# Another order of the first weight loads, turns and v products in an attention and gated-MLP kernel

### Which function is being tuned?

```python
scores = scale * np.matmul(q_c, k_c.transpose(0, 1, 2, 4, 3))
attn = softmax(scores)                       # 64 x 64 chunks
x = np.matmul(attn, v_c)                     # (8, 576, 512) in all
...
h = np.maximum(x @ w_in, 0.0)                # w_in 512 x 1024
u, v = (h[..., :d_ff // 2], h[..., d_ff // 2:])
v_n = (v - mu) / np.sqrt(var + 1e-06)
v_s = np.einsum('ts,bsd->btd', w_spatial, v_n) + b_spatial[None, :, None]
gated = u * v_s
return (gated @ w_out).astype(np.float32)
...
```

### What was edited?

The steps of two ticks stand in another order: v 0 comes ahead of scores 3, and v 1 ends tick 3 in place of tick 4. The v half of w_in is loaded right after the first queries and keys, the u half after those of tile 3 and the values of tile 2. The two v weight splits are done together after tile 0's softmax, the two u splits after tile 3's, with none after tiles 1 and 2. The turns of tiles 0 to 3 write the bank that the first u product will use, and wait for the copy of the turn before them instead of for x.

```diff
@@ tick_steps
         stages = [stages[n] for n in (1, 3, 4, 2, 0, 5, 6, 7)]
+        if k == 3:
+            return [("values", 1), ("v", 0), ("scores", 3), ("turn", 2), ("exp", 3), ("norm", 0), ("normalise", 3), ("v", 1)]
+        if k == 4:
+            return [("scores", 4), ("values", 2), ("exp", 4), ("turn", 3), ("normalise", 4)]
...
+def turn_bank(t):
+
+    return projection_bank("u_ahead", 0) if t <= GT else 6
...
@@ SyncE
             load_qk(0, 0)
-            load_qk(0, 1)
-            load_v(0, 0)
             for half in (1, 0):
                 cols = slice(half * DM, (half + 1) * DM)
                 sp.dma_start(wi_raw[:, :, cols], w_in[:, :, cols]).then_inc(weights_landed[1 - half], 16)
-                load_qk(0, 3 - half)
-                load_v(0, 2 - half)
+                if half:
+                    load_qk(0, 1)
+                    load_v(0, 0)
+                    load_qk(0, 2)
+                    load_v(0, 1)
+                    load_qk(0, 3)
+                    load_v(0, 2)
...
@@ GpSimd (ScalarE has the same with round_weight)
                 if step == "normalise":
-                    split_weight(a)
+                    for n in {0: (0, 1), 1: (), 2: (), 3: (2, 3)}.get(a, (a,)):
+                        split_weight(n)
...
@@ ScalarE, turn
-                        nc.scalar.copy(pt_sb[:], ps[:, 6]).then_inc(turn_copied, 1)
+                        nc.scalar.copy(pt_sb[:], ps[:, turn_bank(t)]).then_inc(turn_copied, 1)
...
@@ TensorE, turn
-                    if n > 0:
+                    bank = turn_bank(t)
+                    if bank == 6:
                         pe.wait_ge(x_lo, n)
+                    elif n > 0:
+                        pe.wait_ge(turn_copied, n)
...
@@ TensorE, u_ahead
                         if k == 0:
                             pe.wait_ge(weights_ready, U_SPLIT)
+                            if pair == 0:
+                                pe.wait_ge(turn_copied, GT + 1)
```

More of the change, by code:

```diff
@@ L1085, in _ @@
                 if step == "normalise":
-                    round_weight(a)
+                    for n in {0: (0, 1), 1: (), 2: (), 3: (2, 3)}.get(a, (a,)):
+                        round_weight(n)
             with act.Fori(0, PAIRS - 1) as i:
@@ L1363, in attention @@
                     pe.wait_ge(probs_done, n + 1)
-                    if n > 0:
+                    bank = turn_bank(t)
+                    if bank == 6:
                         pe.wait_ge(x_lo, n)
+                    elif n > 0:
+                        pe.wait_ge(turn_copied, n)
                     for h in range(KC):
-                        last = nc.tensor.transpose(ps[:, 6, h * P:(h + 1) * P],
+                        last = nc.tensor.transpose(ps[:, bank, h * P:(h + 1) * P],
                                                    p_sb[:, t % 2, h].rearrange("p e k -> p (e k)"), ident[:])
```

### Where does the old version spend its time?

How to read it: one execution, slowest core, us unless ns; L and a number is a source line. 1 busy time by engine, 2 the same in 40 slices (tenths; PEclk the granted TensorE clock), 3 DMA queues, 4 the chain that set the end, 5 groups by cost and what they waited for, 6 DMA issues and landing times.

```text
span 1290.8 us, 25083 instructions
## 1 busy us (share of the span) xinstructions
PE 1268.1 (98%) x9572; PEld 1136.2 (88%) x9572; DVE 729.5 (57%) x1268; ACT 585.1 (45%) x1227; POOL 252.9 (20%) x333
## 2 busy tenths in 40 slices
PE   6999999999999998999999999999999999999998
PEld 5899889889978997888898899999999999999997
DVE  6868547844864566856656655454643344334434
ACT  4545535643563436545444544444533333333332
POOL 5403111210311155400000000007811011101110
PEclk9999999999999999999999999999999999999999
DMA  9333403421340348566666646545642454235521
GB/s 312 79 99 89 142 1 91 123 82 42 80 129 10 102 149 298 174 237 226 235 213 221 237 170 229 196 165 194 245 160 84 181 213 181 97 147 212 211 95 38
DMA packets 128125, 199.80 MB, mean 155 GB/s; under 512 B 49104, under 2 KB 71760, under 8 KB 127760
## 3 DMA queue, kind: packets, MB, share of 16 engines
q1 hardware_dynamic: 117216, 162.88, 37.8%
q0 software_dynamic: 10800, 35.40, 7.5%
HBM read 120.11 MB, written 78.12 MB: 154 GB/s over the span
## 4 chain that ended last, share of the span: by engine, by line
PE 85%; DVE 6%; ACT 4%; issue 2%; DMA 1%; POOL 1%; SPq 0%; DVEq 0%; ACTq 0%
PE ps L1340 18%; PE ps L1341 18%; PE ps L1342 18%; PE ps L1527 9%; PE ps L1526 9%; PE ps L1525 9%; DMA qk_in<-in_qkv 1%; PE ps L1357 1%; DVE vg_l L1188 1%; PE ps L1384 1%; ACT pt_sb L888 1%; DVE p_sb L1129 1%; DVE ssum L1123 1%; DVE ssum L1125 1%; ACT vg_h L939 1%
## 5 line engine op out<-in xcount | busy, mean ns | idle before, releaser
L1525 PE MATMUL ps<-u_items,c1w 128*128 128x256 f32 x848 | 239.1, 282 | 1.7 <-POOL c1w L814 1.3
L1527 PE MATMUL ps<-u_items,c1w 128*128 128x256 f32 x848 | 239.9, 283 | 0.0
L1526 PE MATMUL ps<-u_items,c1w 128*128 128x256 f32 x848 | 239.8, 283 | 0.0
L1340 PE MATMUL ps<-c,hid 128*128 128x512 f32 x576 | 227.7, 395 | 0.0
L1341 PE MATMUL ps<-c,hid 128*128 128x512 f32 x576 | 227.3, 395 | 0.0
L1342 PE MATMUL ps<-c,hid 128*128 128x512 f32 x576 | 224.2, 389 | 0.0
L1273 DVE TENSOR_TENSOR prods<-prods 128x512 f32<-128x512 f32 x72 | 51.4, 714 | 261.9 <-ACT prods L1062 261.9
L1525 PEld LDWEIGHTS ps<-u_items,c1w 128*128 128x128 f32 x848 | 161.7, 191 | 13.5 <-POOL c1w L814 1.7
L1526 PEld LDWEIGHTS ps<-u_items,c1w 128*128 128x128 f32 x848 | 161.7, 191 | 9.5
L1527 PEld LDWEIGHTS ps<-u_items,c1w 128*128 128x128 f32 x848 | 161.7, 191 | 0.0
L1342 PEld LDWEIGHTS ps<-c,hid 128*128 128x128 f32 x576 | 108.3, 188 | 24.8
(11 more groups left out here) (149 smaller groups left out, 2793.1 us busy)
## 6 DMA issues: line engine op xcount, KB each, us to landing
items_d<-u_items SPq DMA_DIRECT2D x63, 512.0 KB, 3.6
u_items<-items_d SPq DMA_DIRECT2D x43, 512.0 KB, 9.0
qk_in<-in_qkv SPq DMA_DIRECT2D x36, 512.0 KB, 3.9
late_items<-items_d SPq DMA_DIRECT2D x20, 512.0 KB, 12.2
zx_raw<-x SPq DMA_DIRECT2D x36, 256.0 KB, 3.0
xu<-x SPq DMA_DIRECT2D x36, 256.0 KB, 3.5
u_d<-xu SPq DMA_DIRECT2D x36, 256.0 KB, 3.6
part_d<-o_sb POOLq DMA_DIRECT2D x36, 256.0 KB, 3.4
```

What stands on the lines that cost most here:

```text
L1340: nc.tensor.matmul(outs, lh, rh, start=first, stop=False)
L1525: nc.tensor.matmul(o, hi, u[:, 0, c], start=first and c == 0, stop=False, skip_group_check=True)
L1526: nc.tensor.matmul(o, hi, u[:, 1, c], start=False, stop=False, skip_group_check=True)
L1527: last = nc.tensor.matmul(o, lo, u[:, 0, c], start=False, stop=stop and c == 1, skip_group_check=True)
```

### What were the times without the change?

| what | value |
|---|---|
| median of 3 runs | 1293.2 us (1292.53 to 1295.12) |
| the profiled execution | 1292.48 us |
| its span | 1290.8 us |
| TensorE busy (PE) | 1268.1 us, 98% |
| VectorE busy (DVE) | 729.5 us, 57% |
| ScalarE busy (ACT) | 585.1 us, 45% |
| GpSimd busy (POOL) | 252.9 us, 20% |
| VectorE busy in 40 to 60 us | 18.62 us of 20 |

### Faster or slower?

Change in run time: +0.44%.

The kernel after takes 1299.74 us (median of 6 runs, 1297.27 to 1301.27) against 1293.68 us before: the ratio is 1.0044, with a 95% interval of 1.0033 to 1.0054, so it is slower by about 5.7 us (6.1 us between the two medians; the interval is that of the ratio, and costs below go by the ratio unless a median is named). A second set of runs on another occasion gave 1297.94 against 1293.26 us, ratio 1.0036 (1.0021 to 1.0050), 4.7 us. The profiled execution took 1297.27 us (before 1292.48), with a span of 1295.6 us (before 1290.8), so its trace has 4.8 us to explain.

A forecast was written before the change was run, and what follows sets the result against it. TensorE, busy for 98% of the span, was taken to bound the kernel, with shifts and new waits going through nearly one to one. Terms of -0.9, +1.3 and +2.1 gave about +2.5 us: 1295.7 us, range 1292.3 to 1298.5.

The forecast's parts named there:

- The mechanism on VectorE: VectorE idle from about 20.7 to about 24.3 us, then statistics, scores 3 and softmax 3 in a row to about 29.9.
- The sum of +2.5 us: Whole kernel: gain of 0.9 us at v 0, wait of 1.3 at turn 3, 2.1 more by v 2.
- v 0 near 19.0 us, a gain of about 0.9 us at equal work: First v product: begins near 19.0 us, before at 20.53; with scores 3 (0.6 us) still to come, gains about 0.9 us.
- Turn 3 waits 1.3 us for softmax 3: Turn 3 on TensorE: no product stands ahead of it any more, so it waits an estimated 1.3 us.
- Scores 5 and values 3 wait about 2.5 us more, of which the sum took 2.1: TensorE ahead of v 2: waits of about 2.5 us for VectorE and ScalarE; v 2 near 34.4 us, before 31.88.
- ScalarE's two roundings ahead of the relu of v 1: ScalarE rounds both u weight halves, two of 1.03 us, before v 1's relu, helping delay scores 5 and values 3.
- After that VectorE, 94% busy, keeps up with TensorE: Behind v 2's start: VectorE keeps pace with TensorE; the sum has no further term.

### Why was the prediction wrong?

Names: v 0, v 1 and v 2 are the first three v products on TensorE; per tile of 128 tokens there are the scores (q with k), the softmax on VectorE, the turn (transpose of the probabilities) and the values, so turn 3 is that of tile 3.

The measured time, 1299.7 us, lies 1.2 us above the range of 1292.3 to 1298.5; the second set of runs, 1297.9, lies inside it, yet even that is nearly twice the +2.5 us that were forecast. Slower was the right direction for the forecast time, but the greater chance (0.49 against 0.44) was given to a time within 0.2% of before. The mechanism on VectorE was right. The sum of +2.5 us was too small, since it had no term for a lower clock, and one cause was put on the wrong engine.

The main cause is the new order of the steps. With the loads, splits and bank of the change kept and the old order put back, the kernel took 1295.2 us, 1.7 us over the 1293.5 of before (0.4 to 2.8 by the ratio); the whole change costs 5.7 us, or 4.7 in a second set of runs. With the order alone changed, on the kernel before, it cost 3.5 us (interval 2.1 to 5.0). The way it costs is seen in the trace: with v 0 ahead of the scores of tile 3, VectorE's busy time in 20 to 24 us falls from 3.79 us to none, and the softmax that it did there comes later, in one row with two other pieces. TensorE, which had no wait after the first v product, gets waits of 1.10, 2.01 and 0.44 us.

Point by point:

- *v 0 near 19.0 us, a gain of about 0.9 us at equal work.* It began at 18.55 us, and the gain at equal work (up to turn 2) was 0.73 us. The size is right, partly by luck: v 0 began 0.45 us sooner than said, but took 5.04 us in place of 4.42, which no term of the sum held. The gain also would not have lasted in the old order: with that put back, the scores of tile 4 waited 1.80 us for their q and k and started at 25.52 us, before at 25.48. The same bytes stand ahead of these in the queue under both orders of loading, and they landed at 25.4 us, before at 25.0.
- *Turn 3 waits 1.3 us for softmax 3.* It waited 1.10 us. Right.
- *Scores 5 and values 3 wait about 2.5 us more, of which the sum took 2.1.* They waited 2.45 us, and v 2 began at 34.69 us where 34.4 was said. The size was right, the cause was half wrong: ScalarE's two roundings ahead of the relu of v 1 were named beside VectorE. With the second rounding moved away the relu came 2.1 us sooner (0.9 of it beyond what v 0 had gained in that execution), and the stretch from turn 3 to scores 5 only 0.2 us shorter (2.44 against 2.67 us); VectorE's own row of softmax 3, statistics and scores 4 set it.
- *"After that VectorE, 94% busy, keeps up with TensorE", so the sum ends at v 2.* This is the step that failed: the matmuls behind the new waits were taken at their old pace. VectorE did keep up (it was busy for 18.62 of the 20 us from 40 to 60 us before, 93%), but behind the new waits TensorE's granted clock fell to 0.50 (1.2 GHz) in 34 to 36 us, and v 2 took 3.80 us in place of 2.90. With the waits filled by matmuls whose results are overwritten the clock stayed at 1.00, the stretch from turn 3 to turn 4 was 0.9 us shorter (7.76 against 8.65), and the kernel took 1296.2 us in place of 1297.9 in the same set of runs. The sum had no term for it, which makes -0.73 + 1.10 + 2.45 + 0.90 = 3.7 us, the lag that the trace shows at turn 4 and still at 91 us. This term alone would not have put the forecast right: 3.7 us is still less than the measured 5.7 and 4.7. The Trainium skill, page TensorE: Matmul & The Clock Gate, section HAM oscillation — how this bites in real kernels, describes products that start at the lower clock again after a wait; the trace agrees, with 0.50 behind waits of 1.10 and 2.01 us.
- *What came on top.* The trace has 0.9 us more between 479 and 822 us, where a wait of 0.4 us for an eviction on ScalarE grows to 1.2. It was between 0.3 and 2.0 us in the traces of the variants, without a pattern that the change explains; its cause stays open. Nothing shows that lateness alone brings it: the kernel before with 3.5 us of added work ahead of v 2 lost 2.3 us. And the traced execution of the kernel after was its fastest of six, so 0.9 us (by the ratio) to 1.3 us (between the medians) of the cost is in no trace; the second set of runs, at 1297.9, lies close to the trace.

How the cost divides between the halves of the order: with the rest of the change kept, v 0 first with v 1 late took 1297.9 us, v 1 early with v 0 behind the softmax of tile 3 took 1296.2, neither 1295.2. The first of these traces has no lower clock behind its waits of 2.05, 1.80 and 1.28 us, and is 3.0 us late at 91 us. The intervals of the last two ratios, 1.0010 to 1.0029 and 1.0003 to 1.0022, overlap, so only the first half is shown to cost. The 1.7 us that remain with the old order are shown as a median; the one trace of that kernel is 1.0 us late at 88 us, behind a gap of 1.19 us inside one values step. Why the loads, splits and bank should cost anything stays open.

### What carries over to other kernels?

A first product that starts 2 us sooner can be worth less than nothing if it is put ahead of the work that feeds the engine behind it: before moving a step up, write down what the next engine in line does in that time, and when its next input comes. Here a v product moved ahead of scores of 0.6 us left VectorE idle for 4.35 us, in a stage where it was otherwise busy for most of the time, and VectorE did not make that up. And price a new wait of TensorE with the slower matmuls that can stand behind it too: here waits of 3.5 us cost 0.9 us on top.

### What did the runs show of the hardware that was not expected?

- The length of TensorE's waits alone did not decide whether the clock fell. With v 1 early and v 0 behind the softmax of tile 3, waits of 1.58 and 1.49 us with scores between them were followed by a granted clock of 0.50 for over 5 us, and v 2 took 5.18 us in place of 2.90. In the kernel after, waits of 1.10, 2.01 and 0.44 us cost 0.9 us; with work added ahead of v 2, a stop of 1.65 us was followed by 0.50 for 3 us. With v 0 first and v 1 late, waits of 2.05 and 1.80 us, some 5 us of work apart, left it at 1.00.
- The same code runs at a different pace from one execution to another. In five traces whose programs are the same up to there (v 0 first, new loads), v 0, twelve matmuls, with scores 3 behind it, took 4.0 to 5.1 us; the two traces of the kernel after itself agree at 5.0 and 5.1.
- The granted clock of the records and the pace of the matmuls can differ at the start. In the kernel after the clock reads 1.00 from 20 to 24 us, while the 512-column matmuls step 0.43 us apart up to 22.98 us and 0.23 later; in the trace with the second u split later the record shows 0.54 in 17 to 20 us and 0.68 in 20 to 21. The Trainium skill, page TensorE: Matmul & The Clock Gate, section Seeing it yourself, warns that such events were seen to be unreliable; the trace agrees, with 1.00 beside steps of 0.43 us, so here the steps of the matmuls were trusted.
- In two of the traces TensorE stopped for 1.19 and 1.65 us in the middle of one values step, after 14 of 32 matmuls, where the program has no wait. It was not in the trace of the kernel before. In both, the DMA queue that carries instructions moved a packet within 1.5 us ahead of the stop; so it did at 29 to 30 us in the kernel before, without one. What stops it isn't shown.
- The profile's "issue" can hide a semaphore: the wait of 2.01 us put down to it ended 0.1 us after the VectorE instruction on which the program waits there.
